# Attention, routing and two expert stages in one kernel: seven row buffers, router tiles all resident, early weight split on other engines, and filler products on TensorE in the routing chain

### What does this kernel compute?

```python
# q, k, v: [4, 8, 576, 64]; heads 0..3 see a local window of 32, heads 4..7 keys of the same class mod 32
attn_out = softmax(mask(q @ k.T / 8)) @ v
x = attn_out.transpose(0, 2, 1, 3).reshape(2304, 512)
# first stage: one of 8 experts per token (D 512, F 1024)
logits = x @ w_gate
e = argmax(logits); gate = softmax(logits)[e]; eom = sigmoid(x @ w_output_gate)[e]
x = gate * eom * (relu(x @ w1[e]) @ w2[e])
# second stage (F2 1536)
xn = x / sqrt(mean(x * x) + 1e-6) * rms_g
out = (silu(xn @ w_gate) * (xn @ w_val)) @ w_out
```

### What does the change do?

- Attention writes its rows into seven buffers instead of two, and waits for a store seven units back.
- All 18 router tiles have a buffer of their own. Twelve of them lie where the split chunks 2 and 3 of the first expert go later. Loads of x are issued by batch, ahead of the loads of those chunks.
- The early split of chunks 0 and 1 leaves VectorE's attention loop: ScalarE makes the high parts between router groups and GpSimd the low parts.
- The router has four banks instead of three, transposes a group ahead, and transposes the logits of a group one group later, while the next ones are still to come. VectorE's first routing steps run on each half of the tiles.
- The two products for the slots' ids go to GpSimd and ScalarE; TensorE's id products wait per three tiles.
- The first slot's low part is made by VectorE from PSUM instead of by GpSimd from a second copy; chunk 2 is split before it, chunk 3 after the scales.
- TensorE issues 4 or 8 constant products (128x512 each, into bank 3 that nothing reads) after the logits, after single steps of the routing chain and around the first slot's transposes.

```diff
...
 QK_AHEAD = QKB + LEAD - 1
 QSB = 4
+XO = 7
...
         v_class = a("v_class", [P, CLASSES, HL, DV])
-        x_g = a("x_g", [P, 2 * MTT, D])
+        x_g = [a(f"x_g{i}", [P, D]) for i in range(2 * MTT)]
         xg_t = a("xg_t", [P, 2, 2, KD, MT], FP32R)
+
+        for start in (2 * CH, PART + 2 * CH):
+            a = Region(ARENA + start * 4, ARENA + (start + 2 * CH) * 4)
+            x_g += [a(f"x_g{i}", [P, D]) for i in range(len(x_g), min(len(x_g) + 8, NT))]
 
         a = Region(RING1, STAGE)
         lg_t = a("lg_t", [4 * E, N])
 
-        w = Region(WORK + 3 * HL * P * 4, END)
+        w = Region(WORK, END)
         probs = w("probs", [P, 2, HL, P])
         probs_t = w("probs_t", [P, 2, HL, P])
-        x_out = w("x_out", [P, 2, HL * DH])
+        x_out = w("x_out", [P, XO, HL * DH])
...
 
-        XG_BANK = [0, 1, 4]
+        XG_BANK = [0, 1, 4, 5]
...
-                sp.dma_start(x_g[:, t % (2 * MTT), :], X[t * P:(t + 1) * P, :]).then_inc(x_loaded[t % (2 * MTT)], 16)
+                sp.dma_start(x_g[t][:, :], X[t * P:(t + 1) * P, :]).then_inc(x_loaded[t], 16)
 
             def rows_stored(batches):
-                for i in range(2):
-                    sp.wait_ge(x_stored[i], 16 * batches * UNITS // 2)
...
-                load_x(t)
+            for batches, tiles in ((2, range(0, 2 * S // P)), (3, range(2 * S // P, 3 * S // P)),
+                                   (B, range(3 * S // P, NT))):
+                rows_stored(batches)
+                for t in tiles:
+                    load_x(t)
             for ch in range(2, EC):
                 expert_chunk(ONE(0), ch, ch, before=ch - 1)
-            for t in range(2 * MTT, NT):
-                if t == 2 * MTT:
-                    rows_stored(3)
-                if t == 3 * S // P:
-                    rows_stored(B)
-                load_x(t)
 
             for ch in range(EC):
                 if ch == 2:
 
-                    sp.wait_ge(logits_ready, 1)
+                    sp.wait_ge(logits_ready, 2)
...
 
 
-            for i in range(2):
-                pool.wait_ge(x_stored[i], 16 * NU // 2)
+            def early_low_part(half):
+                ch, first = divmod(half, 2)
+                n = CH // 2
+                at = ch * CH + first * n
+                pool.wait_ge(early_high, half + 1)
+                low = pool.tensor_tensor(arena[:, at + PART:at + PART + n], stage[:, 2 + ch, first * n:(first + 1) * n],
+                                         arena[:, at:at + n].bitcast(FP32), ALU.subtract)
+                if first:
+                    low.then_inc(chunks_ready, 1)
+
+            for half in range(4):
+                early_low_part(half)
+            for i in range(XO):
+                pool.wait_ge(x_stored[i], 16 * NU // XO)
+            pool.wait_ge(in_slot_ready, 1)
+            pool.tensor_tensor(id_parts[:, :, 0, :], in_slot[:, :, :],
+                               t_edge[:, :].unsqueeze(2).to_broadcast([P, NT, SLOTS]), ALU.mult).then_inc(parts_ready, 1)
             pool.wait_ge(slots_known, 1)
             for ring in range(2):
                 gather_slot(ring, slot_tok[:, ring:ring + 1])
             for ring in range(2):
                 pick_ids(ring + 2, ring)
-            x_low_part(0)
             pool.wait_ge(ids_picked, 1)
             pool.wait_ge(x_tr_ready, 1)
...
+            def early_high_part(half):
+                ch, first = divmod(half, 2)
+                n = CH // 2
+                at = ch * CH + first * n
+                if first:
+                    act.wait_ge(stage_loaded[2 + ch], 16)
+                else:
+                    act.wait_ge(early_loaded[ch], 16)
+                act.activation(arena[:, at:at + n], stage[:, 2 + ch, first * n:(first + 1) * n], ACT.Copy)\
+                   .then_inc(early_high, 1)
+
+            for k in range(MTT):
+                copy_high_x(k)
+            for g in range(NM):
+                for k in range((g + 1) * MTT, min((g + 2) * MTT, NT)):
+                    copy_high_x(k)
+                if g < 4:
+                    early_high_part(g)
+                copy_logits(g)
+            act.wait_ge(rel_ready, 2)
             act.activation(r_exp[:, :, :], r_rel[:, :, :], ACT.Exp).then_inc(exp_ready, 1)
             act.wait_ge(gsel_ready, 1)
             act.activation(r_gexp[:, :], r_gsel[:, :], ACT.Exp, scale=-1.0).then_inc(gexp_ready, 1)
 
 
+            act.wait_ge(in_slot_ready, 1)
+            act.activation(id_parts[:, :, 1, :], in_slot[:, :, :], ACT.Copy, scale=own_no[:, 0:1])\
+               .then_inc(parts_ready, 1)
+
             def copy_xT(s, ring):
 
...
+            def copy_first_xT():
+
+                act.wait_ge(x_tr_ready, 1)
+                src = ps[:, 2, :].rearrange("p (c t) -> p c t", c=KD)
+                act.activation(x_t[:, 0, :, :], src, ACT.Copy).then_inc(x_copied, 1)
 
...
+            copy_first_xT()
             act.wait_ge(routed, 3)
-            copy_xT(0, 0)
...
-                dve.tensor_tensor(x_out[0:nq, r, :].rearrange("p (h d) -> p h d", h=HL), heads[:, :, 0:DH],
+                if b_off is not None:
+
+                    dve.wait_ge(x_stored[j % XO], b_off * (16 * UNITS // XO) + j // XO * 16)
+                dve.tensor_tensor(x_out[0:nq, j % XO, :].rearrange("p (h d) -> p h d", h=HL), heads[:, :, 0:DH],
                                   rinv[0:nq, r, :].unsqueeze(2).to_broadcast([nq, HL, DH]),
                                   ALU.mult).then_inc(attn_copied, 1)
...
-            EARLY_SPLITS = [NU - 9, NU - 8, NU - 7, NU - 6]
-
-            def early_split(half):
-                ch, first = divmod(half, 2)
-                at, n = ch * CH + first * (CH // 2), CH // 2
-                if first:
-                    dve.wait_ge(stage_loaded[2 + ch], 16)
-                else:
-                    dve.wait_ge(early_loaded[ch], 16)
-                raw = stage[:, 2 + ch % 2, first * n:(first + 1) * n]
-                dve.tensor_copy(arena[:, at:at + n], raw).then_inc(early_high, 1)
-                dve.wait_ge(early_high, half + 1)
-                low = dve.tensor_tensor(arena[:, at + PART:at + PART + n], raw, arena[:, at:at + n].bitcast(FP32),
-                                        ALU.subtract)
-                if first:
-                    low.then_inc(chunks_ready, 1)
-
...
+            for half in range(2):
+                at, n = half * (NT // 2), NT // 2
+                now = slice(at, at + n)
+                wide = lambda ap: ap.unsqueeze(2).to_broadcast([P, n, E])
+                dve.wait_ge(logits_ready, half + 1)
+                both = ps[:, 6 + half, 0:n * 4 * E].rearrange("p (t a e) -> p t a e", t=n, a=2)
+                link(dve.tensor_copy(lg[:, now, :], both[:, :, 1, :]))
+                link(dve.tensor_tensor(lg[:, now, :], both[:, :, 0, :], lg[:, now, :], ALU.add))
+                link(dve.tensor_reduce(r_max[:, now], lg[:, now, 0:E], AX.X, ALU.max))
+                dve.tensor_tensor(r_rel[:, now, :], lg[:, now, 0:E], wide(r_max[:, now]), ALU.subtract)\
...
+
...
+                dve.wait_ge(hot_ready, half + 1)
+                link(dve.tensor_tensor(r_g[:, now, :], r_hot16[:, now, :], lg[:, now, E:2 * E], ALU.mult))
             dve.tensor_reduce(r_gsel[:, :], r_g[:, :, :], AX.X, ALU.add).then_inc(gsel_ready, 1)
 
...
-            link(dve.tensor_tensor(in_slot[:, :, :], slot_no[:, :].unsqueeze(1).to_broadcast([P, NT, SLOTS]),
-                                   in_slots(r_hi[:, :]), ALU.is_equal))
-            dve.tensor_tensor(id_parts[:, :, 0, :], in_slot[:, :, :], in_slots(t_edge[:, :]), ALU.mult)
-            dve.tensor_scalar(id_parts[:, :, 1, :], in_slot[:, :, :], own_no[:, 0:1], None, ALU.mult)
+            dve.tensor_tensor(in_slot[:, :, :], slot_no[:, :].unsqueeze(1).to_broadcast([P, NT, SLOTS]),
+                              in_slots(r_hi[:, :]), ALU.is_equal).then_inc(in_slot_ready, 1)
             for t in range(NT):
                 one_hot = dve.tensor_scalar(in_row[:, t, :], row_no[:, :], r_lo[:, t:t + 1], None, ALU.is_equal)
-                if t % (NT // 2) == NT // 2 - 1:
+                if t % MTT == MTT - 1:
                     one_hot.then_inc(places_ready, 1)
...
+            def split_chunk(ch):
+                at = ch * CH
+                split(ch, ch, 2, arena[:, at:at + CH], arena[:, at + PART:at + PART + CH])
+
+            dve.wait_ge(chunks_ready, 2)
+            split_chunk(2)
+            dve.wait_ge(x_copied, 1)
+            dve.tensor_tensor(x_t[:, 1, :, :], ps[:, 2, :].rearrange("p (c t) -> p c t", c=KD),
+                              x_t[:, 0, :, :].bitcast(FP32), ALU.subtract).then_inc(x0_low, 1)
...
+            split_chunk(3)
             split_expert(1, 1)
...
+            def transpose_x(k):
+                pe.wait_ge(x_loaded[k], 16)
+                if k >= 4:
+
+                    pe.wait_ge(xg_low_copied, k - 3)
...
+            def transpose_logits(g):
+                pe.wait_ge(lg_t_copied, g + 1)
```

(151 more changed lines are left out.)

30 lines of the change are left out of this document (12 added, 18 removed).

### Where does the old version spend its time?

How to read it: one execution, slowest core, us unless ns; L and a number is a source line. 1 busy time by engine, 2 the same in 40 slices (tenths; PEclk the granted TensorE clock), 3 DMA queues, 4 the chain that set the end, 5 groups by cost and what they waited for, 6 DMA issues and landing times.

```text
span 996.4 us, 17076 instructions
## 1 busy us (share of the span) xinstructions
PE 935.6 (94%) x5584; PEld 819.0 (82%) x5585; DVE 453.2 (45%) x758; ACT 326.2 (33%) x767; POOL 234.5 (24%) x294
## 2 busy tenths in 40 slices
PE   9999986289999999999958999999999999999998
PEld 6788764178888888888847999999999999999997
DVE  5588764962462466627015533333333333332322
ACT  5466534044444444444422222121211211221111
POOL 2233320254654655546321000000000000000000
PEclk9699959599999999999987999999999999999999
DMA  7576763281542545517113001001001000000000
GB/s 170 126 178 167 208 201 116 66 325 47 207 156 102 206 158 206 184 46 233 47 40 130 1 22 43 1 22 43 0 21 42 0 21 19 23 0 0 33 1 33
DMA packets 94404, 90.72 MB, mean 91 GB/s; under 512 B 65088, under 2 KB 65536, under 8 KB 94368
## 3 DMA queue, kind: packets, MB, share of 16 engines
q1 hardware_dynamic: 84640, 67.68, 22.2%
q0 software_dynamic: 6128, 16.01, 5.1%
q10 hardware_dynamic: 3600, 6.57, 1.7%
HBM read 74.23 MB, written 16.00 MB: 91 GB/s over the span
## 4 chain that ended last, share of the span: by engine, by line
PE 89%; DVE 5%; DMA 3%; issue 1%; ACT 1%; POOL 0%; ACTq 0%; DVEq 0%; POOLq 0%
PE ps L1511 30%; PE ps L1529 15%; PE ps L1434 14%; PE ps L1418 13%; PE ps L1286 3%; PE ps L1264 3%; PE ps L1446 2%; PE ps L1274 2%; PE ps L1240 2%; DMA x_rows<-x_out 2%; PE ps L1397 1%; PE ps L1254 1%; PE ps L1343 1%; PE ps L1488 1%; DVE arena L991 1%
## 5 line engine op out<-in xcount | busy, mean ns | idle before, releaser
L1511 PE MATMUL ps<-n_t,arena 128*128 (+1 forms) x1728 | 314.7, 337 | 1.4 <-DVE n_t L1159 1.4
L1511 PEld LDWEIGHTS ps<-n_t,arena 128*128 128x128 f32 x1728 | 304.9, 189 | 8.2 <-DVE n_t L1159 1.8
L1529 PE MATMUL ps<-arena,u_split 128*128 128x512 f32 x648 | 164.0, 397 | 0.9 <-DVE u_split L1172 0.9
L1418 PE MATMUL ps<-arena,x_t 128*128 x600 | 144.4, 397 | 6.2 <-POOL x_t L575 3.4
L1434 PE MATMUL ps<-arena,h_t 128*128 x600 | 145.3, 396 | 3.5 <-POOL h_t L584 3.5
L988 DVE CAST arena<-stage 128x2048 fp32r<-128x2048 f32 x39 | 65.9, 1691 | 171.8 <-PE ps L1434 168.6
L1529 PEld LDWEIGHTS ps<-arena,u_split 128*128 128x128 f32 x648 | 119.7, 188 | 24.2 <-ACT u_split L839 1.3
L1418 PEld LDWEIGHTS ps<-arena,x_t 128*128 128x128 f32 x600 | 112.1, 190 | 29.0 <-issue 6.8
L1434 PEld LDWEIGHTS ps<-arena,h_t 128*128 128x128 f32 x600 | 110.6, 188 | 28.8 <-issue 6.5
L1165 DVE TENSOR_TENSOR act_u<-act_u,ps 128x384 f32<-128x384 f32 x72 | 39.8, 553 | 184.5 <-ACT act_u L828 184.5
L584 POOL TENSOR_TENSOR h_t<-h_raw_t,h_t 128x512 fp32r<-128x512 f32 x50 | 87.3, 1748 | 128.3 <-ACT h_raw_t L764 127.9
(11 more groups left out here) (164 smaller groups left out, 896.3 us busy)
## 6 DMA issues: line engine op xcount, KB each, us to landing
stage<-in_moe_w_dram SPq DMA_DIRECT2D x30, 1024.0 KB, 5.2
y_slots<-y_out ACTq DMA_DIRECT2D x25, 256.5 KB, 2.7
x_g<-x_rows SPq DMA_DIRECT2D x18, 256.0 KB, 3.2
out_dram<-o_buf SPq DMA_DIRECT2D x18, 256.0 KB, 2.0
v_local<-in_v_dram SPq DMA_DIRECT2D x24, 128.0 KB, 2.7
stage<-in_moe_w_gate_dram SPq DMA_DIRECT2D x3, 1024.0 KB
stage<-in_moe_w_val_dram SPq DMA_DIRECT2D x3, 1024.0 KB, 5.0
stage<-in_moe_w_out_dram SPq DMA_DIRECT2D x3, 1024.0 KB, 5.0
```

Of the source, the lines that this page charges most:

```text
L1418: last = mm_(ps[:, f, :], x_t[:, pa, cc, :], arena[:, bass.ds(off + col, 512)], start=cc == 0 and n == 0, stop=cc == KD - 1 and n == 2)
L1511: last = mm_(ps[:, 2 * n + j % 2, 0:MT], arena[:, col:col + P], rows, start=cc == 0 and i == 0, stop=cc == KD - 1 and i == 2)
L1529: last = mm_(ps[:, 4 + t, :], u_split[:, j % 2, pa, t * P:(t + 1) * P], arena[:, at + pb * CH:at + pb * CH + 512], start=j == 0 and i == 0 ...
```

### How fast was the old version?

| | |
|---|---|
| median of 3 runs | 998.89 us |
| profiled execution, its own time | 997.99 us |
| its span | 996.4 us |
| mean granted clock of TensorE | 0.957 |
| PE / DVE / ACT / POOL busy | 935.6 / 453.2 / 326.2 / 234.5 us |
| chain that ended last | PE 89%, DVE 5%, DMA 3% |
| in that chain, the stores of rows (x_rows<-x_out) | 2% |

### What did the forecast say?

TensorE was taken as full from about 210 us, with everything before it serial, so savings there come off the end. Attention 12, router 6, routing chain 1.5 and first slot 3.5 sum to 23 us: 976 us, range 963 to 987.

### What happened to the run time?

Faster: a run takes 2.6% less time than it did.

The changed kernel took 973.42 us (median of 4 runs, 970.14 to 975.08), the kernel before 999.26 us in the same comparison: ratio 0.9742, 95% interval 0.9700 to 0.9784. The profiled execution took 975.08 us with a span of 973.4 us, 23.0 us shorter than the profiled execution before. The medians lie 25.8 us apart; the profiled execution of the changed kernel was, with one other, the slowest of its four.

The account below looks back on a forecast made before the run.

Parts of the forecast that it names:

- attention: Stage before the router: 12 us won, 11 from seven row buffers and 1 at most from moving the early split.
- the router: Router stage: group matmuls every 3.2 us instead of 4.05, 5 us won; 1 us more for the transposes of the logits.
- the routing chain: After the router: the halved chain, and parts of the ids moved off VectorE, win 1.5 us.
- the first slot: First slot of the experts: 2 us from the low part, 2 us from the up product, less 0.5 for spins: 3.5 us.
- The row buffers: In attention: seven buffers instead of two cover a store; part becomes other waits, so 11 us won.
- The 20 us that the chain gave to stores: In attention: the page gives waits for row-buffer stores 2% of the span, some 20 us.
- The early split: In attention: taking the early splits off VectorE adds 1 us at most on top of the buffers.
- The share that I read: In attention's second 25 us, VectorE is busy for only 13.9 us, with the clock down to 0.66.
- The two effects named: First slot: low part 0.7 us instead of 1.87 and one ScalarE copy less, 2 us; first up product, 2 us.
- the queued constant products: First slot: constant products hold the clock for the up product, 2 us less; queued spins may take 0.5 us back.
- The rest of the kernel: From about 210 us to the end: TensorE is full and the change leaves that stage alone.

### Why was the prediction right, and where it was not?

The forecast was 976 us (963 to 987), from a sum of 23 us; the measured median is 973.4 us, 25.8 us below the 999.26 us before, and the two profiled spans are 23.0 us apart. The direction was right. That the sum agrees so well is luck: in the profiles attention gave 8.5 us more than its 12 (11 for the buffers, 1 for the split), the router 0.9 us more than its 6, the routing chain 0.2 us less than its 1.5, the first slot 6.4 us less than its 3.5, and 2.8 us were lost at the start and in the last stage, where nothing was forecast.

**The row buffers, forecast 11 us: the right mechanism, a little too small.** Seven buffers were to cover the store waits that stood in the chain. With two buffers put back into the changed kernel, the time is 987.6 us, 14.2 us more, and attention is 12.4 us longer in the profile; with seven buffers alone in the kernel before, it is 986.8 us, 11.5 us below the 998.3 us of the kernel before, measured beside it, and attention is 13.3 us shorter. The way to the 11 us was not right in its parts. The 20 us that the chain gave to stores are their whole lengths, from issue to landing; VectorE itself waited for them for 6.1 us. What made up for that is the clock, which had no term of its own. Before, TensorE stood still for 1.3 us at 27 us, as the rows of unit 5 waited for a store; the granted clock fell to 0.50 at 29 us and came back at about 46 us, and from unit 5 to unit 15 it took 27.4 us instead of 20.4 us. One block of 3.5 us of VectorE work in the changed kernel, ahead of the rows of the same unit, leaves TensorE idle for 4.0 us; it costs 4.3 us on the spot and 5.3 us more in the ten units behind it, at a clock of 0.50: 983.6 us against 973.4 us. This shows that an idle stretch can cost the clock and more time behind it than in it; that the shorter one of 1.3 us did so in the kernel before is read from the order of events there, and no run shows it alone. The Trainium skill (TensorE: Matmul & The Clock Gate, "Part 1: The HAM clock gate") gives the clock two levels, 1.2 and 2.4 GHz. The trace agrees, with 0.50 and 1.00 as the levels of the granted clock. The Trainium skill (TensorE: Matmul & The Clock Gate, "HAM oscillation — how this bites in real kernels") also tells of waits for transfers behind which the products run at the lower clock. The trace agrees in kind, here with a store that a buffer waits for; but the waits told of there are of 3 to 5 us, and the idle stretch here was 1.3 us.

**The early split, forecast 1 us at most: the step that failed in attention.** I took the split for work in VectorE's idle time. A unit of the last batch takes 1.71 us without it, with VectorE busy for nine tenths of that and TensorE for all of it, and 3.32 us with it, with VectorE busy throughout. So the split turned VectorE into the engine that sets the pace, and the four splits were 6.4 us on the path. Put back on VectorE in the changed kernel, they cost 8.5 us of attention in the profile and 10.2 us of the median (983.7 us), where 1 us was counted. The share that I read, 13.9 of 25 us busy, came from the stretch where the clock was down; the stretch at full clock, 75 to 100 us, with 20.9 of 25 us, comes nearer to the last units. That the work had moved elsewhere cost little: ScalarE's four halves took 1.07 us each and GpSimd's 2.38 us each, inside the router, which TensorE bounds. That stage took 18.94 us with them and 18.94 us with the split back on VectorE.

**The router, forecast 6 us: right.** It won 6.85 us in the profiles. The logits of the groups follow every 3.14 us in place of 4.04 us (3.2 us was the forecast), with transposes and products back to back on TensorE. No run put the router's parts back alone, so which of them brought it is argued from the trace.

**The routing chain, forecast 1.5 us: right.** It won 1.3 us in the profiles, also without a run of its own. Of the work taken off VectorE a part came back: its 18 one-hot steps took 3.71 us, 3.01 us before.

**The first slot, forecast 3.5 us won: wrong in sign, 2.85 us lost.** The two effects named are there (the low part in 0.69 instead of 1.87 us, the first up product in 5.74 instead of 7.49 us, of which only the first half had run at the lower clock). I had let the queued constant products take 0.5 us of it. They took far more: in the program they stand behind the loads of the slot's registers, and they begin at 163.2 us, when TensorE has been idle for 5.2 us and the clock has already fallen; 16 of them run for 5.65 us in front of the transposes, which could have begun by then. Without the 20 products around these transposes the first slot's stage is 2.3 us shorter in the profile, and the time is 970.1 us, 3.4 us less; with all 40 constant products gone it is 969.9 us. They are a small cost in this change, not a gain. The second up product also went from 5.71 to 7.35 us: from 181.0 to 184.4 us the clock is at 0.50, behind 2.8 us in which TensorE is idle until GpSimd's low part of the second slot (2.25 us) is done. It is as slow (7.31 us) without the 20 products. The kernel before had an idle stretch of the same length there (2.77 us) and kept its clock at 1.00, so the length of the gap does not decide it, and the cause of this loss is open.

**The rest of the kernel, forecast as untouched and full.** TensorE is not full all the way: before, it is busy for 11.4 of the 25 us from 500 to 525 us, and 16.7 us pass between the expert stage's last down product and the second stage's first product. It is 16.6 us in the changed kernel, so the forecast did not suffer from it.

**The main cause** of the measured outcome is attention, 20.5 of the 23.0 us between the profiled spans: two row buffers, whose store waits came with stretches at TensorE's lower clock, and a weight split on VectorE where that engine had hardly any time to spare. Each put back alone makes attention 12.4 and 8.5 us longer, 20.9 us together, about the whole gain. What stays open is which idle stretch costs the clock: with two buffers in the changed kernel the waits near 30 us did not and those near 115 us did. The last 1.9 us, lost between the first down product and the end, where the products are the same, go with 3.4 us more at the lower clock in that execution; with two row buffers, or with the split back, that stage took no longer than before.

### What carries over to other kernels?

Price a short wait that reaches TensorE by what comes behind it too: look for the stretch in which the granted clock is down and count from the idle stretch that began it. Whether extra work fits into an engine's idle time has to be read in the very stretch where it runs, with the clock at its usual level, not from a mean or a slowed stretch. And the chain's share of a store is its whole length, not what its end made others wait. Before adding filler products, ask what TensorE has to do right behind them. Here those in the gaps of the routing chain held the clock where only short products ran, and changed nothing that could be measured; those behind a register load were a queue in front of real work.

### What did the runs show of the hardware that was not expected?

- An idle stretch of TensorE of 1.3 us was followed by some 17 us at half clock in the kernel before, while TensorE was counted busy for 16.5 of 17.1 us; one of 4.0 us, in the kernel with the block on VectorE, by 13.7 us. With two row buffers in the changed kernel 0.9 us at the same place left the clock at 1.00.
- Ahead of the second up product 2.77 us without work left the clock at 1.00 in the kernel before, and 2.79 us were followed by 3.4 us at 0.50 in the changed kernel.
- Constant products did not bring the clock back at once: those that started at 163.2 us in the changed kernel ran at 0.50 up to about 167 us.
- GpSimd needed 2.38 us for a 128x1024 subtraction that VectorE did in 1.22 us; ScalarE needed 1.07 us for a copy that VectorE did in 0.68 us.
